# Attention units in five visits of two score levels, with alternating q buffers

## The edit

A unit has five visits instead of seven: visits 1, 2 and 3 do two levels of scores each, into two halves of the same pair of banks, visit 4 the last scores times v and the transposes, and visit 0 of the next unit both k-v products. The scaled q is written to another buffer (q_odd and the loaded one in turn), with its unscaled half copied by ScalarE. DVE, ScalarE and GpSimd do a part of a visit's work "late", behind the next block's leaky step. There are 13 visits ahead of the first MLP instead of 17, and 10 instead of 14 in each of its first five tiles, none of them between accumulation and next h block. The y copies go to raw copies of x instead of one buffer. The first loads are reordered (k, decay, q, then half of the first w3 block and w_out2 in quarters), the later ones with them, and two chunks of w_out are split before the first MLP.

```diff
-VISITS = LEVELS + 1
-SCORES = 3
+VISITS = 5
+SCORES = 2
 EARLY = 2 * VISITS + 3
-W3_AT = [0, 0, 0, 2] + [4] * 13
-W_IN_AT = {6: 0, 7: 1, 8: 2, 10: 3, 11: 4, 12: 5, 13: 6, 14: 7}
-SLOTS = list(range(0, 4 * VISITS, 2))
+W3_FIRST = 0
+W3_AT = [0, 5, 5, 4, 4, 4, 5, 5, 4, 4, 4, 5, 4]
+W_IN_AT = {2: 0, 3: 1, 4: 2, 5: 3, 6: 4, 7: 5, 9: 6, 10: 7}
+W_OUT_AT = {11: 0, 12: 1}
+WP_RING = 4
+SLOTS = [2, 4, 6, 10, 14, 18, 20, 22, 26, 30]
...
+        def q_at(u, l):
+            return q_odd if l % 2 else qb[u % 2]
+        def slot(l):
+            return SLOT * (l % 2)
...
+        def q_update_waits(eng, u, l):
+            if l == 0:
+                eng.wait_ge(s_q[u % 2], 16 * (u // 2 + 1))
+            if u or l:
+                eng.wait_ge(s_rect, LEVELS * u + l)
+                eng.wait_ge(s_qu, LEVELS * u + l)
+                eng.wait_ge(s_ql, LEVELS * u + l)
...
             sp.dma_start(kb_sb[0:ROWS, 0, :], kb[0, :, 0:WIDTH]).then_inc(s_k0, 16)
+            sp.dma_start(kb_sb[0:ROWS, 1, :], kb[0, :, WIDTH:2 * WIDTH]).then_inc(s_kb, 16)
             load_q(0)
-            sp.dma_start(kb_sb[0:ROWS, 1, :], kb[0, :, WIDTH:2 * WIDTH]).then_inc(s_kb, 16)
+            sp.dma_start(w3_flat[:, 0:F2 * P // 2], w3t[0, :, 0:F2 * P // 2]).then_inc(s_w3_first, 16)
+            load_w_out2(0)
+            load_w_out2(1)
...
         def attention_pe(pe, u, k):
-            if k < 2 and u:
-                k_v_product(pe, u - 1, k)
-            if k == 2 and u:
-                q_state(pe, u - 1, 3)
-            if k < LEVELS and u < UNITS:
-                score_product(pe, u, k)
             if k == 0 and u:
+                k_v_product(pe, u - 1, 0)
+                k_v_product(pe, u - 1, 1)
                 q_state(pe, u - 1, 0)
+            if k == 1 and u < UNITS:
+                score_product(pe, u, 0)
+                score_product(pe, u, 1)
             if k == 1 and u:
-                q_state(pe, u - 1, 1)
-                q_state(pe, u - 1, 2)
-            if k == 3:
+                for c in range(1, SUBS):
+                    q_state(pe, u - 1, c)
...
+            if k == 2:
+                score_product(pe, u, 2)
+                score_product(pe, u, 3)
                 scores_v(pe, u, 0)
                 scores_v(pe, u, 1)
+            if k == 3:
+                score_product(pe, u, 4)
+                score_product(pe, u, 5)
+                scores_v(pe, u, 2)
+                scores_v(pe, u, 3)
             if k == 4:
-                scores_v(pe, u, 2)
-            if k == 5:
-                scores_v(pe, u, 3)
-                scores_v(pe, u, 4)
-            if k == 6:
+                scores_v(pe, u, 4)
                 scores_v(pe, u, 5)
                 k_transposes(pe, u)
...
                     h_block(i, f)
-                    for u, k in visits_in(i, 2 * f):
+                    for u, k in visits_in(i, f):
                         attention_pe(pe, u, k)
...
+            if k == 1 or k == 2:
+                q_right(dve, u, 2 * k - 1)
+                masked_scores(dve, u, 2 * k - 2)
+            if k == 3:
+                masked_scores(dve, u, 4)
+                masked_scores(dve, u, 5)
...
+            if k == 1 or k == 2:
+                q_right(dve, u, 2 * k)
+                masked_scores(dve, u, 2 * k - 1)
...
+        def q_left(act, u, l):
+            q_update_waits(act, u, l)
+            act.copy(halves(l, q_at(u, l + 1)[0:ROWS, :], 0), halves(l, q_at(u, l)[0:ROWS, :], 0)).then_inc(s_ql, 1)
```

More of the change, by code:

```diff
@@ L50 @@
 FIN = F2 - 1 + DK
-KV = SLOT
+KVCOLS = PAIRS * HD
 def third(u):
@@ L112, in build @@
     x_hi[1], _ = at("x_hi1", [P, DK, TOK], F32R)
+    x_raw = [at(f"x_raw{r}", [P, DK, TOK], where=w)[0] for r, w in enumerate((x_raw_at, early))]
     w_out2_sb, _ = at("w_out2_sb", [P, F2, DM], where=early)
@@ L119, in build @@
     x2_out, x2_out_at = at("x2_out", [P, DK, TOK])
-    wp_stage = [at(f"wp_stage{r}", [P, DM], where=x2_out_at + 4 * DM * r)[0] for r in range(2)]
+    wp_stage = [at(f"wp_stage{r}", [P, DM], where=x2_out_at + 4 * DM * r)[0] for r in range(WP_RING)]
     wi_hi, wi_hi_at = at("w_in_hi", [P, DK, FF1], F32R)
@@ L159, in build @@
         s_first = sem("first_v_and_k_loaded")
-        s_qu = sem("q_updated")
+        s_qu = sem("q_right_updated")
+        s_ql = sem("q_left_copied")
         s_ku = sem("k_left_updated")
@@ L185, in build @@
         s_wclo = sem("wc_lo_written")
-        s_w2 = [sem(f"w_out2_loaded{r}") for r in range(2)]
+        s_w2 = [sem(f"w_out2_loaded{r}") for r in range(F2 // 2)]
+        s_w3_first = sem("first_w3_half_loaded")
         s_w3 = [sem(f"w3_loaded{r}") for r in range(RING)]
@@ L189, in build @@
         s_wpc = sem("w3_w_out_copied")
-        s_wps = [sem(f"w3_w_out_stored{r}") for r in range(2)]
+        s_wps = [sem(f"w3_w_out_stored{r}") for r in range(WP_RING)]
         s_wpl = [sem(f"w3_w_out_loaded{m}") for m in range(F2)]
@@ L237, in cols, with x_rows @@
             return slice(CHUNK * j, CHUNK * (j + 1))
-        def score_banks(u, l):
-            return more if u < 2 and l % 2 == 1 else sc
+        def q_at(u, l):
+            return q_odd if l % 2 else qb[u % 2]
+        def slot(l):
+            return SLOT * (l % 2)
         def score_tile(l):
             return scores[l % SCORES][:, :, :, :]
+        def x_rows(u, rows, k):
+            return x_raw[u // 2 % 2][rows, k, SPAN * (u % 2):SPAN * (u % 2 + 1)]
         def state_before(u, c):
@@ L270, in used, with visits_in, visits_before @@
             return FIN * (n // F2) + (n % F2 + 1 if n % F2 < F2 - 1 else FIN)
-        def visits_in(i, n):
-            if i >= TILES - 1 or n not in SLOTS:
+        def visits_in(i, f):
+            if i < 0 or i >= TILES - 1 or 2 * f not in SLOTS:
                 return []
-            return [divmod(EARLY + 2 * VISITS * i + SLOTS.index(n), VISITS)]
+            return [divmod(EARLY + 2 * VISITS * i + SLOTS.index(2 * f), VISITS)]
+        def visits_before(i, f):
+            return visits_in(i, f - 1) if f else visits_in(i - 1, F1 - 1)
         def k_update_waits(eng, u, l):
@@ L281, in k_update_waits @@
                 eng.wait_ge(s_k0, 16)
-            elif l == 0:
+                return
+            if l == 0:
                 eng.wait_ge(s_kb, 16 * (u + 1))
-                eng.wait_ge(s_tr, 2 * u)
-            else:
-                eng.wait_ge(s_ku, LEVELS * u + l)
-                eng.wait_ge(s_kr, LEVELS * u + l)
+            eng.wait_ge(s_ku, LEVELS * u + l)
+            eng.wait_ge(s_kr, LEVELS * u + l)
+            if l == 1:
+                if u:
+                    eng.wait_ge(s_tr, 2 * u)
+            else:
                 eng.wait_ge(s_rect, LEVELS * u + l)
+        def q_update_waits(eng, u, l):
+            if l == 0:
+                eng.wait_ge(s_q[u % 2], 16 * (u // 2 + 1))
[3 more added lines that the diff above has]
+                eng.wait_ge(s_ql, LEVELS * u + l)
         def sp_program(sp):
@@ L405, in sp_program @@
             sp.dma_start(alpha_sb[:, :], alpha).then_inc(s_const, 16)
-            load_w3(1)
+            load_w_in(0)
+            load_w_in(1)
             load_first(0)
@@ L409, in sp_program @@
             load_kb(1)
-            load_w3(2)
             load_q(1)
-            load_w_in(0)
-            load_w_in(1)
+            load_w3(3)
+            store_wp(0)
+            store_wp(1)
+            load_w3(4)
+            load_w_in(2)
             load_v_low(1)
-            load_w3(3)
+            load_w_in(3)
+            load_w3(5)
             load_v_high(1)
-            store_wp(0)
-            load_w_in(2)
+            load_w_in(4)
+            store_wp(2)
+            load_v_rows(1)
+            load_w_in(5)
             load_kb(2)
[L420 to L424, removed]
+            load_q(2)
             move_last_pair(0)
-            load_q(2)
-            load_w_in(5)
-            load_w3(5)
+            load_w3(6)
+            store_wp(3)
+            load_w_in(6)
             load_first(1)
-            store_wp(2)
-            load_w_in(6)
-            load_w3(6)
             load_w_in(7)
             load_v_low(2)
-            store_wp(3)
-            load_v_high(2)
             load_w3(7)
             store_wp(4)
+            load_v_high(2)
             load_w_out(0)
+            load_v_rows(2)
             load_w_out(1)
+            store_wp(5)
+            move_last_pair(1)
             load_kb(3)
-            load_v_rows(2)
-            move_last_pair(1)
             load_q(3)
-            store_wp(5)
+            load_w_out(2)
+            load_w_out(3)
             store_wp(6)
             store_wp(7)
-            load_w_out(2)
-            load_w_out(3)
             for i in range(TILES - 1):
@@ L455, in sp_program @@
                 load_v_high(u + 1)
+                load_v_rows(u + 1)
                 if i == 0:
                     load_w_out(4)
+                    load_w_out(5)
+                move_last_pair(u)
                 if u + 2 < UNITS:
```

(213 more changed lines are left out.)

50 lines of the change are left out of this document (24 added, 26 removed).

## The program it belongs to

```python
for t in range(S):
    state = alpha[:, :, t, :, None] * state + einsum('bhd,bhe->bhde', k[:, :, t], v[:, :, t])
    y[:, :, t] = einsum('bhd,bhde->bhe', q[:, :, t], state)
x = y.transpose(0, 2, 1, 3).reshape(3072, 384)
h = x @ w_in                                     # 384 x 2048
x = (maximum(h, 0) + moe_alpha * minimum(h, 0)) @ w_out   # 2048 x 384
out = ((x @ w1) * (x @ w2)) @ w3 @ w_out2        # 384 x 1024 twice, 1024 x 1024, 1024 x 384
```

## Where the time went without the edit

| | before |
|---|---|
| median of 3 runs | 887.5 us |
| the profiled execution's own time | 887.95 us |
| its span | 886.1 us |
| PE busy | 863.9 us (98%) |
| DVE busy | 419.7 us (47%) |
| GpSimd (POOL) busy | 288.4 us (33%) |
| ScalarE (ACT) busy | 249.5 us (28%) |
| PE on the chain that ended last | 94% of the span |

### Profiler output for the unedited kernel

How to read it: one execution, slowest core, us unless ns; L and a number is a source line. 1 busy time by engine, 2 the same in 40 slices (tenths; PEclk the granted TensorE clock), 3 DMA queues, 4 the chain that set the end, 5 groups by cost and what they waited for, 6 DMA issues and landing times.

```text
span 886.1 us, 21505 instructions
## 1 busy us (share of the span) xinstructions
PE 863.9 (98%) x9328; PEld 690.9 (78%) x9328; DVE 419.7 (47%) x584; ACT 249.5 (28%) x443; POOL 288.4 (33%) x284
## 2 busy tenths in 40 slices
PE   4899999999999999999999999999999999999998
PEld 3566788787888787788787788878888888888886
DVE  3354686647655765567656445532222222223121
ACT  2243333332223222322232133222222322222212
POOL 5343556555546554556455233310000000000000
PEclk9999999999999999999999999999999999999999
DMA  9686344223313230323020015020101102020000
GB/s 308 196 264 233 91 122 132 81 91 91 101 40 96 85 114 28 115 63 115 27 94 22 2 58 176 20 72 1 37 37 34 38 1 72 0 72 1 36 1 36
DMA packets 26509, 70.93 MB, mean 80 GB/s; under 512 B 3968, under 2 KB 7744, under 8 KB 25184
## 3 DMA queue, kind: packets, MB, share of 16 engines
q1 hardware_dynamic: 26416, 69.56, 25.0%
HBM read 57.36 MB, written 11.01 MB: 77 GB/s over the span
## 4 chain that ended last, share of the span: by engine, by line
PE 94%; DVE 2%; issue 1%; DMA 1%; ACT 1%; SPq 0%; ACTq 0%; DVEq 0%
PE bank L264 14%; PE bank L265 14%; PE bank L266 14%; PE more_score_banks L264 9%; PE more_score_banks L265 7%; PE more_score_banks L266 7%; PE bank L640 5%; PE score_banks L532 4%; PE bank L551 4%; PE score_banks L264 4%; PE score_banks L265 4%; PE score_banks L266 4%; PE bank L599 1%; PE score_banks L580 1%; PE score_banks L563 1%
## 5 line engine op out<-in xcount | busy, mean ns | idle before, releaser
L952 POOL TENSOR_TENSOR g_lo<-g,g_hi 128x512 fp32r<-128x512 f32 x96 | 125.2, 1305 | 104.3 <-ACT g_hi L1047 104.3
L1047 ACT CAST g_hi<-g 128x512 fp32r<-128x512 f32 x96 | 59.7, 622 | 348.4 <-DVE g L852 346.0
L850 DVE TENSOR_SCALAR g<-bank,alpha_sb 128x512 f32<-128x512 f32 x96 | 72.0, 750 | 178.6 <-PE bank L266 177.4
L889 DVE TENSOR_TENSOR ab<-a_sb,bank 128x512 f32<-128x512 f32 x48 | 33.0, 687 | 186.3 <-PE bank L266 126.3
L264 PE MATMUL bank<-x_hi,w_in_hi 128*128 128x512 f32 x288 | 113.1, 393 | 1.9 <-DVE g L852 1.2
L265 PE MATMUL bank<-x_lo,w_in_hi 128*128 128x512 f32 x288 | 112.2, 390 | 0.0
L266 PE MATMUL bank<-x_hi,w_in_lo 128*128 128x512 f32 x288 | 112.0, 389 | 0.0
L908 POOL TENSOR_TENSOR k_decayed<-k_decayed,products 112x512 f32<-112x512 f32 x60 | 72.1, 1201 | 111.6 <-PE score_banks L532 107.5
L264 PE MATMUL more_score_banks<-g_hi,w_out_hi 128*128 128x512 f32 x192 | 82.5, 430 | 0.0
L265 PE MATMUL more_score_banks<-g_lo,w_out_hi 128*128 128x512 f32 x192 | 75.5, 393 | 0.0
L266 PE MATMUL more_score_banks<-g_hi,w_out_lo 128*128 128x512 f32 x192 | 75.1, 391 | 0.0
(11 more groups left out here) (99 smaller groups left out, 1575.0 us busy)
## 6 DMA issues: line engine op xcount, KB each, us to landing
k_and_decay<-k_and_decay_columns SPq DMA_DIRECT2D x11, 896.0 KB, 6.0
v_sets_sb<-v_sets SPq DMA_DIRECT2D x12, 768.0 KB, 5.0
q<-q_columns SPq DMA_DIRECT2D x12, 448.0 KB, 4.3
v_sets_sb<-v_sets SPq DMA_DIRECT2D x12, 384.0 KB, 3.8
v_rows_sb<-v_rows SPq DMA_DIRECT2D x12, 384.0 KB, 5.0
first_mlp_out<-x_out SPq DMA_DIRECT2D x18, 256.0 KB, 2.3
x_lo<-first_mlp_out SPq DMA_DIRECT2D x6, 768.0 KB, 4.8
out<-out_sb SPq DMA_DIRECT2D x18, 256.0 KB, 2.2
```

Source lines behind the costliest of these rows:

```text
L850: dve.tensor_scalar(t, h_bank[:, :], 0.0, alpha_sb[:, f:f + 1], ALU.min, ALU.mult).then_inc(s_neg, 1)
L952: pool.tensor_tensor(g_lo[n % RING][:, :], g[n % 2][:, :], g_hi[n % RING][:, :].bitcast(F32), ALU.subtract).then_inc(s_glo, 1)
L1047: act.copy(g_hi[n % RING][:, :], g[n % 2][:, :]).then_inc(s_ghi, 1)
```

## On the chip

Slower: a run takes 0.8% more time than it did.

The changed kernel takes 894.78 us (median of 18 runs, 891.81 to 896.51) against 887.2 us before: a ratio of 1.008, 95% interval 1.0068 to 1.0093. It is slower by 0.8%, where 1.3% faster was forecast.

What follows compares the result with a forecast made beforehand. PE was taken to set the time, on 94% of the chain that ended last and busy for 98% of the span. Savings of 3.6 + 1.2 + 6.4 + 0.3 = 11.5 us from 887.5 gave 876.0 us, range 867 to 886.

Steps and rivals of the forecast that it cites:

- the reordered loads lie on engines with time to spare, off the path: Load queue: issuing the loads in the new order was claimed to be off the critical path, with no time counted.
- 3.6 us of idle time won between 10 and 30 us: Ahead of the first MLP: half of PE's idle 4.2 and 2.9 us was to be filled, about 3.6 us.
- the first product, whose delay was counted as nothing: Start of the kernel: q loaded third makes the very first product start a little later, counted as nothing.
- The 0.3 us of the four early visits: Early visits: four go, but an in-between w3 group is left out too, so only 0.3 us was counted.
- 1.2 us between 90 and 100 us from the earlier w_out splits: Between 90 and 100 us: PE's idle 1.2 us was to go, since two w_out chunks are split earlier.
- 6.4 us from twenty fewer turns: First MLP: twenty of seventy visits go, each saving 0.32 us of pipeline fill between large products and visit, 6.4 us.
- The fear for the other side: First MLP: PE waits 0.5 us per visit on DVE scalings in 50 visits, 906.6 us; over 1% slower, chance 0.09.
- ScalarE's copies of q: ScalarE: its new copies of q were claimed to lie on an engine with time to spare, off the path.

## Looking back

### Why the prediction was wrong

The main cause of the measured outcome is the order of the load queue that the change brought, with splits of the w_in chunks that stand early in DVE's program, and not the five visits. With that order alone put right, and the same transfers, visits and arithmetic, the kernel took 880.83 us instead of 894.78, 0.9% under the kernel before (ratio 0.9909, 0.9875 to 0.9943). With the order left as it was and the splits one or two visits later it took 886.69 us.

- **The step that failed** is that the reordered loads lie on engines with time to spare, off the path. Their engine has time, but it issues in program order. Up to 36.5 us it waited to store rows of the w3 product that need TensorE's sixteenth product, and from 38.8 to 53.7 us for the twenty-fourth, to load a w3 block that is used from 77.7 us on; loads of w_in stood behind each. DVE, in program order too, waited 11.8 us for a chunk behind the first wait, ahead of state steps, and 6.9 us for one behind the second, ahead of masks, and TensorE waited 6.5 and 3.3 us for those. In the first stage TensorE was idle for 24.5 us instead of 16.8, and behind the 6.5 us, at a granted clock of 0.50 up to 54.7 us, ten w3 instructions took 5.49 us instead of 3.49. The stage (all that stands ahead of the first MLP) grew by 12.9 us, 1.4 us of it work moved in from the first MLP. With the order put right TensorE was idle there for 7.9 us less and busy for 4.6 us less with the same products. With the loads of the six late chunks left out the kernel took 881.6 us, no less than with the better order: the late chunks account for all of the difference between the two orders.
- **3.6 us of idle time won between 10 and 30 us**: this came. TensorE was idle there for 3.8 us instead of 7.1. But the first product, whose delay was counted as nothing, started at 8.37 us instead of 7.52, and with the queue put right the whole stage still took 87.1 us against 86.75, so it was only 1.0 us shorter for the same work. TensorE stood there for 3.5, 1.9 and 1.0 us with no semaphore to wait for; the first of these stops was in the kernel before too, with 2.5 us. It went when 1.7 MB of loads were held back, so full DMA engines made it; holding them cost nearly as much, 3.15 us, in a later wait for k, and the time stayed at 880.5 us. The 0.3 us of the four early visits no run shows by itself.
- **1.2 us between 90 and 100 us from the earlier w_out splits**: this did not come. In the changed kernel TensorE waits 1.6 us between the first two h blocks, for the leaky step, which has neither a visit nor an accumulation beside it in the first block.
- **6.4 us from twenty fewer turns**: the mechanism was right, its size a little low. TensorE's busy time in the first MLP fell by 8.8 us in the changed kernel (495.69 to 486.90); less the 1.4 us of moved work that is 7.4 us, 0.37 a visit instead of 0.32 (0.42 with the queue put right, where the busy time was 485.85). That turns are the whole of it was not tried by itself. Of the 8.8 us 3.8 went again to idle time, 3.3 of it one stop without a semaphore behind the loads of a unit's k, decay and q back to back.
- **The fear for the other side**, that TensorE would wait for two scalings and two masks between paired levels, named the wrong wait: with the queue put right no wait for a mask is left and only 0.4 us for a scaling. The kernel became slower by another way than the one that was priced.
- **ScalarE's copies of q**, also put off the path, did no harm by the 38.7 us that ScalarE was busy longer (249.5 to 288.2). ScalarE matters by its order: with the splits later, and with the loads held back, it stood before a late k, and TensorE waited 4.9 and 3.15 us for what came next on it.

### What to carry to other kernels

An engine that only issues transfers has time to spare and can still set the end: read its list in order, and for every wait in it ask what stands behind, when that is wanted, and when the wait ends. Put a load that waits for far progress behind those that are wanted earlier, and the split of a loaded chunk no earlier in an engine's program than the chunk can be there, when work that the critical engine waits for stands behind it: one or two visits later was enough here to take off waits of 6.5 and 3.3 us. Loads that share full DMA engines need the same look, since what was held back for one stop came back as another wait. And a delay of a few microseconds ahead of TensorE is to be priced with the slower products after it: here 4.6 us on 7.9 us of waits.

### What the runs showed of the hardware

TensorE stopped for 3.5 to 4.2 us where no semaphore held it, in the changed kernel and in the three runs made from it that leave the early loads where they are, each time behind the 344th matmul instruction of its program, near 24 us. In each, data took 84 to 100% of the 16 DMA engines' time during the stop, and one packet of instructions stood among the data (among 284 packets in the kernel with the order put right). The kernel before had the stop too, 2.5 us behind its 345th; data took 71% of the engines during it and 99.9% in the 5.6 us ahead of it. Holding back 1.7 MB of loads took the stop away. A stop of 3.3 us in the changed kernel's first MLP, at 308.3 us, began with full engines and outlasted them: data took about a quarter of their time over its length. The Trainium skill, in "Runtime: NRT & Kernel Launch", section "Instruction fetch mechanics", says that an engine's instruction memory is refilled in 16 KiB blocks over the sequencer's own DMA queue and that crossing a block's end is mostly hidden. The trace agrees on the block (74 instruction packets, 1.21 MB, 16 KB each). It is not hidden at this place of the program, unless, as with the loads held back, the packet goes through while the engines have room.

After a wait of 6.5 us, 32 score products took 1.13 us where they take 0.71 in the same place of the kernel with the order put right, and two w3 products behind the stop at 24 us took 2.72 us where four take 2.85. The Trainium skill, in "TensorE: Matmul & The Clock Gate", Part 1, gives two levels, 1.2 and 2.4 GHz, with the lower one the state after idling; the w3 products agree with the halved speed, and the mean granted clock of 0.73 between 40 and 50 us is made of the two, 1.00 up to 44.3 us and 0.50 from 44.7 on.
